# A first-stage table loaded without its zeros, four fillers fewer, and weight sums in steps 217 to 225

## The edit

Batch 0's table `w1_0` has, beside each value, a zero: of two neighbouring columns one holds the value and the other a zero, by whether the row is even or odd. Before, the full table is loaded with x, piece by piece. After, it comes in half the size with two columns of ones and zeros in front, in two loads, and VectorE multiplies it by each of the two columns into place (`spread_w1`), two instructions for a piece. The fillers behind jobs 9, 11, 13 and 15 are gone. The weight sums stand in steps 217 to 220 and 222 to 225, and their loads where they were.

```diff
-    w1_full = w1.reshape(PGS // 2, 2, PAIR, QP, ROWS).transpose(0, 3, 1, 2, 4)
+    half_rows = np.stack([c, -s], 0).transpose(3, 2, 1, 0).reshape(PGS, PAIR, Q, ROWS // 2)
+    half_rows = np.pad(half_rows, ((0, 0), (0, 0), (0, QP - Q), (0, 0))).transpose(2, 0, 1, 3).reshape(QP, -1)
+    w1_half = np.concatenate([np.pad(same_a, ((0, QP - Q), (0, 0))), half_rows], 1)
...
+        w1_half_0, at = place(at, "w1_half_0", [QP, 2 + PGS * PAIR * (ROWS // 2)])
...
+        HALF_CUTS = [0, 2 + 4 * PAIR * (ROWS // 2), 2 + PGS * PAIR * (ROWS // 2)]
...
-        A1_LOAD, SUM1_AT, T1_AT, SPLIT1_AT = 206, [210, 216], 230, 232
+        A1_LOAD, SUM1_AT, T1_AT, SPLIT1_AT = 206, [217, 222], 230, 232
...
-            def load_w1_0(k):
-                lo, hi = CUTS[k], CUTS[k + 1]
-                i = lo % 2
-                sp.dma_start(w1_0[:, lo:hi, :, :], w1_full[lo // 2, :, i:i + hi - lo, :, :])\
-                  .then_inc(x0_w1_loaded[k], 16)
+            def load_w1_half(k):
+                lo, hi = HALF_CUTS[k], HALF_CUTS[k + 1]
+                sp.dma_start(w1_half_0[:, lo:hi], w1_half[:, lo:hi]).then_inc(w1_half_loaded[k], 16)
...
             for k in range(len(CUTS) - 1):
+                if k in (0, 2):
+                    load_w1_half(k // 2)
                 load_x0(k)
-                load_w1_0(k)
...
+            def spread_w1(k):
+                lo, hi = CUTS[k], CUTS[k + 1]
+                dve.wait_ge(w1_half_loaded[0], 16)
+                if lo >= 4:
+                    dve.wait_ge(w1_half_loaded[1], 16)
+                for a in range(2):
+                    at = PAIR * (ROWS // 2)
+                    nc.vector.tensor_scalar_mul(
+                        w1_0[:, lo:hi, :, :].rearrange("p j i (k a) -> p (j i k) a", a=2)[:, :, a],
+                        w1_half_0[:, 2 + at * lo:2 + at * hi], w1_half_0[:, a:a + 1]).then_inc(w1_0_done, 1)
...
+            for k in range(3):
+                spread_w1(k)
             for j in range(1, PGS, 2):
                 copy_at0(j)
+                if j // 2 + 3 < len(CUTS) - 1:
+                    spread_w1(j // 2 + 3)
...
                 if j in CUTS:
-                    pe.wait_ge(x0_w1_loaded[CUTS.index(j)], 32)
+                    pe.wait_ge(x0_loaded[CUTS.index(j)], 16)
+                    pe.wait_ge(w1_0_done, 2 * (CUTS.index(j) + 1))
...
                 s1_0(j)
-                if j % 2:
+                if j in (1, 3, 5, 7):
                     warm_up(1)
```

More of the change, by code:

```diff
@@ L98, in tables @@
     w23_full = np.concatenate([fwd, np.eye(P), inv[:, first], turn], 1)
-    return [np.ascontiguousarray(v, dtype=np.float32) for v in (w1, w4, w23, w1_full, w4_full, w23_full)]
+    return [np.ascontiguousarray(v, dtype=np.float32) for v in (w1, w4, w23, w1_half, w4_full, w23_full)]
 def filter_rows():
@@ L111, in wait, with build @@
         engine.wait_ge(sem, value)
-def build(nc, x, filt, m1_weights, m2_weights, w1_table, w4_table, w23_table, w1_full, w4_full, w23_full,
+def build(nc, x, filt, m1_weights, m2_weights, w1_table, w4_table, w23_table, w1_half, w4_full, w23_full,
           out):
@@ L210, in build @@
         a_out, at = place_ring(at, "a_out", 3, [ROWS, PAIR, D])
+        a_in_region = at
         a_in, at = place_ring(at, "a_in", 3, [P, PAIR, D])
@@ L261, in build @@
         assert at <= a_out_region
+        w1_half_0, at = place(at, "w1_half_0", [QP, 2 + PGS * PAIR * (ROWS // 2)])
+        assert at <= a_in_region + 2048
         FILT0 = 16
@@ L336, in build @@
         zeros_ready = sem("zeros_ready")
-        x0_w1_loaded = [sem(f"x0_w1_loaded{k}") for k in range(len(CUTS) - 1)]
+        x0_loaded = [sem(f"x0_loaded{k}") for k in range(len(CUTS) - 1)]
+        w1_half_loaded = [sem(f"w1_half_loaded{k}") for k in range(2)]
+        w1_0_done = sem("w1_0_done")
         w23_0_loaded = sem("w23_0_loaded")
@@ L666, in load_x0 @@
                 sp.dma_start(x0[:, PAIR * lo:PAIR * hi, :], x[0, lo // 2, :, i:i + PAIR * (hi - lo), :])\
-                  .then_inc(x0_w1_loaded[k], 16)
-            def load_w1_0(k):
-                lo, hi = CUTS[k], CUTS[k + 1]
-                i = lo % 2
-                sp.dma_start(w1_0[:, lo:hi, :, :], w1_full[lo // 2, :, i:i + hi - lo, :, :])\
-                  .then_inc(x0_w1_loaded[k], 16)
+                  .then_inc(x0_loaded[k], 16)
+            def load_w1_half(k):
+                lo, hi = HALF_CUTS[k], HALF_CUTS[k + 1]
+                sp.dma_start(w1_half_0[:, lo:hi], w1_half[:, lo:hi]).then_inc(w1_half_loaded[k], 16)
             def load_filter0(n):
@@ L2262 @@
     from concourse.bass_utils import run_bass_kernel_spmd
-    w1, w4, w23, w1_full, w4_full, w23_full = tables()
+    w1, w4, w23, w1_half, w4_full, w23_full = tables()
     rows = filter_rows()
@@ L2279 @@
         "w1_table": w1, "w4_table": w4, "w23_table": w23,
-        "w1_full": w1_full, "w4_full": w4_full, "w23_full": w23_full,
+        "w1_half": w1_half, "w4_full": w4_full, "w23_full": w23_full,
     }
```

## The program it belongs to

```python
def _attn_ref(x, filt_r, filt_i):            # x: 4 x 3008 x 256, filters: 1505 x 256
    X = np.fft.rfft(x, axis=1)
    Y = X * (filt_r + 1j * filt_i)[None, :, :]
    return np.fft.irfft(Y, n=x.shape[1], axis=1)

def _moe_ref(x, w_in, w_out):                # 12032 x 256, 256 x 2048, 2048 x 256
    r = np.maximum(x @ w_in, 0.0)
    return (r * r) @ w_out

def _moe2_ref(x, w_gate, w_val, w_out):      # 256 x 1536 twice, 1536 x 256
    g = x @ w_gate
    return (g / (1.0 + np.exp(-g)) * (x @ w_val)) @ w_out
```

## The kernel as it stood

| What | Value |
|---|---|
| Median of 3 runs | 2295.36 us (2293.54 to 2295.84) |
| Profiled execution, its own time | 2294.98 us |
| Its span | 2293.2 us |
| TensorE (PE) busy | 2273.8 us, 99% |
| VectorE (DVE) busy | 1607.5 us, 70% |
| ScalarE (ACT) busy | 1266.4 us, 55% |
| First 7 us: DMA share, rate | 0.77, 200 GB/s |
| 7 to 24 us (first stage of batch 0): TensorE busy, DMA share, rate | 16.52 us, 1.05, 308 GB/s |
| 760 to 770 us: TensorE busy, granted clock | 4.77 us, 0.88 |
| 770 to 780 us: TensorE busy, granted clock | 9.61 us, 0.78 |
| 790 to 800 us: TensorE, VectorE busy | 10.00 us, 7.41 us |
| Loads of `b_in` from 750 to 790 us, to landing | 2.4 / 2.7 / 4.3 us (least, median, most) |

### Profiler output for the unedited kernel

How to read it: one execution, slowest core, us unless ns; L and a number is a source line. 1 busy time by engine, 2 the same in 40 slices (tenths; PEclk the granted TensorE clock), 3 DMA queues, 4 the chain that set the end, 5 groups by cost and what they waited for, 6 DMA issues and landing times.

```text
span 2293.2 us, 30895 instructions
## 1 busy us (share of the span) xinstructions
PE 2273.8 (99%) x10573; PEld 1884.0 (82%) x10573; DVE 1607.5 (70%) x2592; ACT 1266.4 (55%) x2371; POOL 76.7 (3%) x137
## 2 busy tenths in 40 slices
PE   9999999999999999999999999999999999999999
PEld 6788888888888788888888888888888888888887
DVE  5657656765576457777668877777777777777776
ACT  5656655655565446666655555555555555555554
POOL 3100100000000100000000000000000000000000
PEclk9999999999999999999999999999999999999999
DMA  9734443433242310000013101001001011011000
GB/s 292 210 99 131 123 136 111 132 114 97 84 134 86 109 52 10 19 1 19 19 44 132 51 1 37 28 10 37 19 19 37 1 37 37 1 37 35 3 19 19
DMA packets 89452, 148.26 MB, mean 65 GB/s; under 512 B 10172, under 2 KB 39580, under 8 KB 89296
## 3 DMA queue, kind: packets, MB, share of 16 engines
q1 hardware_dynamic: 80864, 131.98, 17.7%
q0 software_dynamic: 8432, 14.31, 2.4%
HBM read 99.58 MB, written 46.66 MB: 64 GB/s over the span
## 4 chain that ended last, share of the span: by engine, by line
PE 94%; DVE 2%; ACT 2%; issue 1%; DMA 1%; POOL 0%; SPq 0%; DVEq 0%; ACTq 0%
PE psum L1796 30%; PE psum L1798 30%; PE psum L1797 30%; PE psum L1926 2%; DVE g_full L1498 1%; PE psum L1817 1%; ACT g_hi L959 0%; ACT prod L1094 0%; PE psum L1805 0%; PE psum L1856 0%; PE psum L1846 0%; DMA a_raw<-m_weights 0%; DVE psum L1485 0%; ACT e_full L959 0%; PE psum L1831 0%
## 5 line engine op out<-in xcount | busy, mean ns | idle before, releaser
L1514 DVE SCALAR_TENSOR_TENSOR prod<-psum,act_out 128x512 f32<-128x512 f32 (+1 forms) x256 | 172.6, 674 | 276.8 <-ACT act_out L1109 275.7
L959 ACT ACTIVATE g_hi<-g_full 128x512 fp32r<-128x512 f32 x392 | 247.2, 631 | 168.4 <-DVE g_full L1498 79.1
L1109 ACT ACTIVATE act_out<-psum 128x512 f32<-128x512 f32 (+1 forms) x256 | 149.6, 584 | 299.4 <-PE psum L1798 297.4
L1796 PE MATMUL psum<-g_hi,m_hi 128*128 128x512 f32 (+1 forms) x768 | 305.4, 398 | 6.8 <-DVE z_raw L1527 5.6
L1343 DVE TENSOR_TENSOR g_lo<-g_full,g_hi 128x512 fp32r<-128x512 f32 x392 | 268.4, 685 | 56.4 <-ACT g_hi L959 52.4
L1798 PE MATMUL psum<-g_hi,m_lo 128*128 128x512 f32 (+1 forms) x768 | 297.1, 387 | 0.0
L1797 PE MATMUL psum<-g_lo,m_hi 128*128 128x512 f32 (+1 forms) x768 | 295.7, 385 | 0.0
L1796 PE MATMUL psum<-g_hi,m_out 128*128 128x512 f32 (+1 forms) x576 | 221.9, 385 | 0.4 <-DVE g_lo L1343 0.4
L1797 PE MATMUL psum<-g_lo,m_out 128*128 128x512 f32 (+1 forms) x576 | 221.6, 385 | 0.0
L1798 PE MATMUL psum<-g_hi,m_out 128*128 128x512 f32 (+1 forms) x576 | 221.5, 385 | 0.0
L1796 PE MATMUL psum<-zq_hi,s_hi 128*128 128x512 f32 x528 | 205.7, 390 | 0.2 <-DVE prod L1548 0.2
(11 more groups left out here) (168 smaller groups left out, 4596.0 us busy)
## 6 DMA issues: line engine op xcount, KB each, us to landing
filt_in<-filt SPq DMA_DIRECT2D x36, 512.0 KB, 4.0
zq_raw<-z_scratch SPq DMA_DIRECT2D x44, 256.0 KB, 3.5
x_in<-x SPq DMA_DIRECT2D x48, 192.0 KB, 3.2
A_scratch<-a_out SPq DMA_DIRECT2D x48, 192.0 KB, 2.2
a_in<-A_scratch SPq DMA_DIRECT2D x36, 256.0 KB, 3.8
B_scratch<-b_out SPq DMA_DIRECT2D x36, 256.0 KB, 2.6
b_in<-B_scratch SPq DMA_DIRECT2D x96, 96.0 KB, 2.7
z_scratch<-z_raw SPq DMA_DIRECT2D x15, 512.0 KB, 4.2
```

What stands on the lines that cost most here:

```text
L959: return nc.scalar.activation(dst, src, ACT.Copy)
L1109: nc.scalar.activation(act_out[n % 2][:, 0:w], psum[:, n % 3, 0:w], ACT.Relu).then_inc(relu_done, 1)
L1514: nc.vector.scalar_tensor_tensor(out=prod[n % 2][:, 0:w], in0=psum[:, n % 3, 0:w], scalar=0.0, in1=act_out[n % 2][:, 0:w], op0=ALU.max, op ...
L1796: nc.tensor.matmul(dst, wh, vh, start=start, stop=False, skip_group_check=True)
```

## Timing with the edit

Run time stayed within half a per cent, down by 0.41%.

| | Before | After |
|---|---|---|
| Median | 2295.6 us (2293.54 to 2297.41, 6 runs) | 2285.8 us (2284.55 to 2287.64, 6 runs) |
| Ratio | | 0.9959, 95% interval 0.9948 to 0.9969 |
| Profiled execution, its own time | 2294.98 us | 2285.97 us |
| Its span | 2293.2 us | 2284.2 us |
| Mean granted clock, profiled execution | 0.999 | 1.000 |

The kernel is faster by 9.8 us, or 0.41%. The forecast was 2286.7 us, with a range from 2284.8 to 2289.3 us.

The account below looks back on a forecast made before the run. TensorE was taken to set the pace almost everywhere except around step 211, where it waits on VectorE. 2295.4 - 7.7 (stall) - 1.0 (fillers) = 2286.7 us, 8 times in 10 between 2284.8 and 2289.3.

Parts of the forecast that it names:

- The stall at step 211: Around step 211, TensorE waits for an output copy queued behind VectorE's first weight sum; moving the sums saves 7.7 us.
- Nothing comes back later: From step 217, seven steps of 3.66 us exceed the missing 6.8 us; sums find VectorE less than half busy.
- Spreading the table hides on VectorE: At the start, spreading costs VectorE perhaps 0.5 us for two jobs, in 1.7 us, and hides.
- Fillers: At the start, four fillers of 0.32 us are dropped; one stands in a wait anyway, so 3 x 0.32 = 1.0 us go.
- The smaller table: At the start, it takes 0.6 MB from the first loads; no time saved was put in the sum.
- The way to the other side: First 60 us: late spread columns or TensorE's clock lost without fillers add about 10 us, ending at 2297 us; slower: 0.02.

## Looking back

### Why the prediction was right, and where a size was off

The main cause first: 7.7 us of the 9.8 us come from the weight sums' move out of step 210, to step 217 and later. With that edit alone the kernel took 2288.4 and 2287.7 us in two measurements, against 2295.2 us before; that is 6.9 and 7.4 us by medians, and 7.7 us where the traces show the step.

**The stall at step 211, forecast at 7.7 us: right, in size and in cause.** VectorE reached the first sum before the weights had landed and sat idle 6.8 us. What made this cost time wasn't the idle VectorE, but what stood behind it in its order: the copy of a finished output bank, for which TensorE sat idle 5.6 us. The rows of the kernel before, in order of time:

```profile
768.32 0.69 DVE L1454 TENSOR_TENSOR h_raw<-a_raw 128x512 f32<-128x512 f32 x1 [6.84 <-DMA a_raw<-m_weights]
769.04 0.69 DVE L1454 TENSOR_TENSOR h_raw<-h_raw,a_raw 128x512 f32<-128x512 f32 x1
769.65 0.68 DVE L1527 COPY z_raw<-psum 128x512 f32<-128x512 f32 x1
770.39 0.80 PE L1796 MATMUL psum<-g_hi,m_hi 128*128 128x512 f32 x1 [5.62 <-DVE z_raw L1527]
```

With that one copy put ahead of the sum, and sums and loads left in place, VectorE still idled 6.0 us and the kernel took 2288.2 us; a wait of 1.7 us of TensorE on ScalarE, which was held up by the same load, was left. With the first sums one step later, still 2.7 us too early for the weights but behind the copy, it took 2287.8 us. The step went from 11.38 to 3.66 us in the change. Of the 7.7 us, 5.6 are the idle time and 2.1 are the products behind it, which ran at the lower granted clock. That ScalarE and VectorE work strictly in order is also stated by the Trainium skill, page "PSUM — Partial Sum Buffer", section "Engine vs sequencer instructions"; the trace agrees: the copy starts at 769.65 us, 0.6 us behind the start of the second sum, while with the copy ahead of the sum it ran at 761.42 us.

**Nothing comes back later: right.** The forecast was that seven steps later the weights have landed and VectorE has room for the sums. In their new place no sum waits for weights, VectorE is busy 5.6 to 7.0 us of 10 with the sums in, and TensorE is busy 10.00 of 10 from 750 to 840 us.

**Spreading the table hides on VectorE, forecast at 0.5 us for two jobs: right.** The two instructions for two jobs take 0.54 us, in the 1.79 us which two jobs need, and the table was there in time even with all fillers gone. What did come late in two executions was x, behind the larger second load of the table: the third pair of jobs waited for it 0.21 us with the table changed alone, and 0.38 us with two products of zeros fewer ahead of the first job.

**Fillers, forecast at 3 x 0.32 = 1.0 us: the size was off.** The distance of a filler's start to the next job's start, 0.32 us, was taken for its price. Without it, two jobs take 1.79 us in place of 2.02 us: each of three saves 0.23 us, and the transposes start 0.71 us sooner. A filler starts 1.70 us behind the first product of its two jobs, but without it the next job starts 1.79 us behind, not 1.70: 0.09 us of the slot are there either way. With the fillers dropped alone, the kernel took 2294.9 us, 0.7 us less; with the fillers alone put back into the kernel after, 2286.75 us against 2285.8 and 2286.05 us. Neither difference of medians is clear of the noise; the 0.71 us are read from the traces, where the first stage takes 16.10 us in place of 16.81.

**The smaller table, forecast at nothing: this term was missed, and its size is known only roughly.** I took the first stage's loads for hidden since TensorE paced the jobs, and didn't follow them to the next user of the same queue. In the profiled execution before, batch 0's last stage, at 61.54 us, waited 0.71 us for data that went out to memory and back; I had read that wait and left it out of the sum. After, the stage starts at 60.06 us without a wait: 0.77 us of lead beyond the fillers' 0.71 us. One execution of each isn't enough here. From the first transpose to the last stage it took 36.8 to 38.3 us in the six profiled executions with the full table and 36.8 to 37.2 us in the five with the half-size one and four or eight fillers between the jobs; the means are 37.5 and 36.9 us. But two of the six had no wait either. With seven transfers and 0.6 MB less ahead, SyncE issues the first of the stores at 32.95 in place of 34.36 us, and the first load back, which waits for them to land, at 47.72 in place of 49.22 us (46.2 to 47.7 us in the five, 47.9 to 49.3 us in the six). That this is how the table works on the wait is read from the traces and was not tested apart. With the table changed alone the kernel took 2293.8 against 2295.6 us, and beside the later sums 2286.75 against 2287.71 us; neither is told from none by its interval.

**The rest up to 9.8 us.** The profiled executions differ by 9.0 us, and 0.71 + 0.77 - 0.25 + 7.72 gives 8.95 us of it (the 0.25 us are lost between the last stage and step 210). The medians differ by 9.8 and 9.3 us. Executions in which the clock falls for a short time near 60 to 80 us weigh in here: with the sums moved alone there were four in eleven, at 2289.6 to 2290.9 us where the other seven took 2285.9 to 2288.4 us; with the whole change there was none in eleven. The medians of the seven and of these eleven, 2287.0 and 2286.0 us, are 1.0 us apart, near the 1.2 us that the start gives by the traces. The profiles of two of the four show the clock falling behind waits of TensorE in that stretch, for batch 0's last data or in the first steps. The smaller table seems to make such executions rarer. Of the kernels with later sums, and with four or eight fillers between the jobs, four of 15 executions with the full table had a mean clock under 1.0, and none of 20 with the half-size one (with the copy moved ahead it was two of seven, but there a wait of 1.7 us is left at step 211). Where the stall is left, it lowers the mean to 0.998 or 0.999 by itself, and 0.997 was seen in 11 of 69 executions with the full table and in one of 22 with the half-size one. Why it would do so stays open.

**The way to the other side, 10 us lost to a late table or a lost clock: it didn't happen, but it was near.** With four more fillers dropped, three of five executions lost the clock and took 2288.7 to 2290.0 us.

### What to carry to other kernels

Look for what stands behind a wait in an engine's order, not at the wait: an instruction that may come too early for its data should stand behind everything that another engine is about to need, and one such copy moved ahead gave 7.0 us by the medians, nearly all that there was to gain. The price of a filler is the change in distance of the work around it, not the filler's own slot. And when TensorE gains time at the start, follow the lead to the next wait for data: without any filler the first stage got 0.8 us shorter, and in the profiled execution the lead ended in a wait of 1.7 us for batch 0's last data, with a lower clock behind it; three of five executions had a mean clock under 1.0; with that wait filled by other products nothing was gained either. A single profile is not enough to price a wait of this size: with the full table it was there in four profiled executions and not in two.

### What the runs showed of the hardware

- The clock. Around the 5.6 us in which TensorE sat idle in one piece, from 764.8 to 770.4 us, the granted clock was 0.88 and 0.78 on the mean of two stretches of 10 us, a shortfall of (0.12 + 0.22) x 10 us = 3.4 us, or 6.8 us at half the clock. By stretches of 1 us it was 0.77 from 767 to 768 us and 0.50 from 768 to 774 us: it fell while TensorE was still idle, where it costs nothing, and the products behind the wait lost only 2.1 us. After a wait of 1.7 us the shortfall was 3.4 us as well, but nearly all of it while TensorE was busy (62 to 70 us in the kernel without fillers). So the short wait cost more in clock than the long one. In another execution a shortfall of (0.24 + 0.50 + 0.11) x 2 us = 1.7 us was seen, half of that. Nor is it certain to come: after a wait of 1.29 us at the same place, one kernel lost the clock, and another with 1.34 us kept it. The Trainium skill, page "TensorE: Matmul & The Clock Gate", section "HAM oscillation — how this bites in real kernels", tells of a kernel whose matmuls run at half the clock after each wait for data; the traces here agree in that, with 3.44 and 3.71 us for 24 products that take 2.89 us otherwise, but the waits of 1.29 and 1.72 us ahead of them are shorter than those that the page tells of.
- The start of a kernel moves by itself: the 14 products of zeros took 4.9 to 6.3 us in different executions of kernels in which they are the same, and the first job starts that much sooner or later. This is up to twice the whole effect of the fillers dropped, 0.71 us. Where it comes from was not looked into.
